# Softmax row sums from ones beside v, inverted over 128x576 on VectorE, in an fp32 attention and expert kernel

### What does this kernel compute?

```python
scores = np.where(mask, q @ k.T * scale, -1e9)     # mask: block of query >= block of key
scores = scores - np.max(scores, axis=-1, keepdims=True)
attn = np.exp(scores)
attn = attn / (np.sum(attn, axis=-1, keepdims=True) + 1e-09)
out = np.matmul(attn, v)
```

### Which lines change?

A buffer `v_one` holds the high part of v in 64 columns and ones in 64 more, so the high-v products give 128 rows: 64 of values and 64 that each hold the row sum. ACT moves the values to `xT` and the sums, with the epsilon added, to `den`, 128 partitions by 576. DVE takes the reciprocal of `den` once a pair and POOL multiplies `xT` by it (DVE for the last pair). The accumulated row sums, the small inversion, the widening and the turn of the inverse are gone. The order of the three products changes, and so do the banks of the turns. The diff, cut to what matters:

```diff
@@ -67,7 +67,7 @@
         k_lo = sb("k_lo", [P, 2, 2, SEQ], F32R)
-        v_hi = sb("v_hi", [P, 2, KT, HD], F32R)
+        v_one = sb("v_one", [P, 2, KT, 2 * HD], F32R)
         v_lo = sb("v_lo", [P, 2, KT, HD], F32R)
...
@@ -75,14 +75,13 @@
         neg_max = sb("neg_max", [P, 2, 9], F32)
-        row_sum = sb("row_sum", [P, 2, 9], F32)
-        row_inv = sb("row_inv", [P, 2, 9], F32)
-        inv_wide = sb("inv_wide", [P, 8, HD], F32)
+        eps = sb("eps", [P, 1], F32)
+        sb("line", [P, 24], F32)
         ident = const["ident"]
         mask_diag = sb("mask_diag", [P, MASK_BLOCK], F32R)
-        sb("line", [P, 16], F32)
         ahead_hi, ahead_lo = (sb(f"ahead_{n}", [P, DC, P], F32R) for n in ("hi", "lo"))
+        den = sb("den", [P, SEQ], F32)
         x_first = xT[:, :].rearrange("p (c t) -> p c t", c=DC)[:, :, 0:P]
...
@@ -229,11 +229,13 @@
                             base=0, pattern=[[0, MASK_BLOCK]], channel_multiplier=1).then_inc(consts, 1)
-            pool.wait_ge(consts, 6)
+            pool.wait_ge(consts, 8)
             g.affine_select(out=half_raw, in_=half_raw, compare_op=ALU.is_ge, fill=0.0,
                             channel_multiplier=MASK_BLOCK).then_inc(consts, 1)
-            pool.wait_ge(consts, 7)
+            pool.wait_ge(consts, 9)
+            g.tensor_copy(v_one[:, :, :, HD:2 * HD].rearrange("p h j d -> p (h j) d"),
+                          prob["C"][:, 0:HD].unsqueeze(1).broadcast_to([P, 2 * KT, HD])).then_inc(consts, 1)
             g.tensor_copy(half_sel[:, :], half_raw).then_inc(consts, 1)
...
@@ -258,11 +260,10 @@
-            def widen(p, b):
-                if not is_first(p):
-                    pool.wait_ge(spread, p)
+            def scale_out(p):
                 wait_alone(pool, inverted, p + 1, walked)
-                g.tensor_copy(inv_wide[:, :, :], row_inv[:, b, 0:8].unsqueeze(2).broadcast_to([P, 8, HD])).then_inc(widened, 1)
+                x = xT[:, bass.ds(p * SEQ, SEQ)]
+                g.tensor_tensor(x, x, den[:, :], ALU.mult).then_inc(out_scaled, 1)
...
@@ -271,12 +272,11 @@
             def pair(p, b, *weights):
-                if not is_first(p):
-                    widen(p - 1, 1 - b)
-                    pool.wait_ge(widened, p)
                 if has(p + 1):
-                    if not is_first(p):
-                        pool.wait_ge(v_split[1], p)
+                    if type(p) is int and p == 1:
+                        pool.wait_ge(v_split[1], 1)
+                    elif not is_first(p):
+                        pool.wait_ge(out_scaled, p - 1)
                     low_q(p + 1, 1 - b)
...
@@ -285,6 +285,8 @@
                 split_v(1, p)
+                if not is_first(p):
+                    scale_out(p - 1)
...
@@ -310,7 +311,7 @@
                     done = nc.scalar.activation(prob[u][:, c0:c0 + w], score[u][:, c0:c0 + w], ACT.Exp,
-                                                bias=neg_max[:, b, c:c + 1], accum_out=row_sum[:, b, c:c + 1])
+                                                bias=neg_max[:, b, c:c + 1])
                 done.then_inc(exped[u], 1)
...
@@ -319,14 +320,23 @@
+            def move(h, p, c0, c1, out, done):
+
+                nc.scalar.activation(den[HD * h:HD * h + HD, c0:c1], out[HD:P, 0:c1 - c0], ACT.Identity,
+                                                bias=eps[HD:P, 0:1])
+                nc.scalar.copy(xT[HD * h:HD * h + HD, bass.ds(p * SEQ + c0, c1 - c0)], out[0:HD, 0:c1 - c0]).then_inc(done, 1)
+
             def copy_lo(h, p):
                 act.wait_ge(pv_lo[h], p + 1)
-                nc.scalar.copy(xT[HD * h:HD * h + HD, bass.ds(p * SEQ, LOW)], o_lo[0:HD, 0:LOW]).then_inc(lo_copied, 1)
+                if not is_first(p):
+                    act.wait_ge(inverted, p)
+                move(h, p, 0, LOW, o_lo, lo_moved)
                 act.wait_ge(pv_hi[h], p + 1)
-                nc.scalar.copy(xT[HD * h:HD * h + HD, bass.ds(p * SEQ + LOW, SEQ - LOW)],
-                               o_hi[0:HD, 0:SEQ - LOW]).then_inc(hi_copied, 1)
+                if not is_first(p):
+                    act.wait_ge(out_scaled, p)
+                move(h, p, LOW, SEQ, o_hi, hi_moved)
...
@@ -419,31 +429,16 @@
-            def invert(p, b):
-
-                for u in UNITS:
-                    dve.wait_ge(exped[u], p + 1)
-                v.tensor_scalar(row_inv[:, b], row_sum[:, b], EPS, None, ALU.add).then_inc(eps_added, 1)
-                dve.wait_ge(eps_added, p + 1)
-                v.reciprocal(row_inv[:, b], row_inv[:, b]).then_inc(inverted, 1)
-
-            def scale_out(p, b):
-
-                dve.wait_ge(spread, p + 1)
-                dve.wait_ge(lo_copied, 2 * p + 2)
-                dve.wait_ge(hi_copied, 2 * p + 2)
-                x = xT[:, bass.ds(p * SEQ, 4 * P)]
-                v.tensor_tensor(x, t_bank("B", 1 - b), x, ALU.mult)
-                for h in (0, 1):
-                    x = xT[HD * h:HD * h + HD, bass.ds(p * SEQ + 4 * P, HD)]
-                    done = v.tensor_tensor(x, inv_tail[HD * h:HD * h + HD, HD * h:HD * h + HD], x, ALU.mult)
-                done.then_inc(out_scaled, 1)
+            def invert(p):
+
+                dve.wait_ge(lo_moved, 2 * p + 2)
+                dve.wait_ge(hi_moved, 2 * p + 2)
+                v.reciprocal(den[:, :], den[:, :]).then_inc(inverted, 1)
                 if back:
-                    invert(p - 1, 1 - b)
                     low("M1", p - 1, 1 - b)
...
@@ -458,7 +453,7 @@
                 if back:
-                    scale_out(p - 1, 1 - b)
+                    invert(p - 1)
                 row_max("M0", p + 1, 1 - b)
...
@@ -485,14 +480,16 @@
             low("M1", LAST, 1)
-            invert(LAST, 1)
-            scale_out(LAST, 1)
+            invert(LAST)
+            dve.wait_ge(inverted, PAIRS)
+            x = xT[:, LAST * SEQ:PAIRS * SEQ]
+            v.tensor_tensor(x, x, den[:, :], ALU.mult).then_inc(out_scaled, 1)
             before = {"L0": "C", "M0": "L1", "D": "M1", "C": "L0", "L1": "M0", "M1": "D"}
-            t_before = {"L0": ("L1", 1), "M0": ("M1", 1), "D": ("L0", 0), "C": ("M0", 0), "L1": ("C", 0)}
+            t_before = {"L0": ("L1", 1), "M0": ("M1", 1), "D": ("L0", 0), "C": ("M0", 0), "L1": ("D", 0), "M1": ("C", 0)}
...
@@ -509,8 +506,6 @@
                         pe.wait_ge(lo_ready["D"], p)
-                        if not (type(p) is int and p == 1):
-                            pe.wait_ge(out_scaled, p - 1)
                     for c0, c1 in ((0, 512), (512, SEQ)):
...
@@ -528,15 +523,9 @@
                 pe.wait_ge(exped[u], p + 1)
-                if u == "M1":
-                    if is_first(p):
-                        pe.wait_ge(lo_ready["D"], 1)
-                    else:
-                        pe.wait_ge(out_scaled, p)
-                else:
-                    unit, ago = t_before[u]
-                    if not (ago and is_first(p)):
-                        pe.wait_ge(lo_ready[unit], p + 1 - ago)
+                unit, ago = t_before[u]
+                if not (ago and is_first(p)):
+                    pe.wait_ge(lo_ready[unit], p + 1 - ago)
                 out = t_bank(u, b)
...
@@ -545,10 +534,11 @@
             def products(out, h, pieces, first, final):
-                steps = [(x, *s) for x in pieces for s in ((v_hi, pt_hi), (v_hi, pt_lo), (v_lo, pt_hi))]
-                for a, ((j, q0, q1, base), vs, ps) in enumerate(steps):
+                ways = ((v_one, 2 * HD, pt_hi), (v_lo, HD, pt_hi), (v_one, 2 * HD, pt_lo))
+                steps = [(x, *s) for x in pieces for s in ways]
+                for a, ((j, q0, q1, base), vs, m, ps) in enumerate(steps):
                     k = P if j < 4 else SEQ - 4 * P
-                    done = t.matmul(out[0:HD, q0 - base:q1 - base], vs[0:k, h, j, :],
+                    done = t.matmul(out[0:m, q0 - base:q1 - base], vs[0:k, h, j, :],
                                     ps[0:k, h, j * PT_STEP + q0:j * PT_STEP + q1],
...
@@ -567,19 +557,10 @@
                     if not (h == 0 and is_first(p)):
-                        pe.wait_ge(hi_copied, 2 * p + h)
+                        pe.wait_ge(hi_moved, 2 * p + h)
                     products(o_hi, h, [(j, LOW, SEQ, LOW) for j in (0, 1)], True, False)
                     products(o_hi, h, [(j, P * j, SEQ, LOW) for j in (2, 3, 4)], False, True).then_inc(pv_hi[h], 1)
-
-            def spread_inverse(p, b, unit):
-                pe.wait_ge(widened, p + 1)
-                pe.wait_ge(*unit)
-                out = t_bank("B", 1 - b)
-                for i in range(4):
-                    t.transpose(out[:, i * P:(i + 1) * P],
-                                inv_wide[:, 2 * i:2 * i + 2, :].rearrange("p h d -> p (h d)"), ident[:, :])
-                t.transpose(inv_tail, row_inv[:, b, 8:9].broadcast_to([P, P]), ident[:, :]).then_inc(spread, 1)
...
@@ -600,15 +581,13 @@
                 score_unit("L0", p + 1, 1 - b)
-                if back:
```

(26 more changed lines are left out.)

### What did one profiled run look like?

The page is one execution under the profiler, slowest core; times in us unless marked ns, Lnnn a source line. Parts: engine busy times, 40 slices in busy tenths (PEclk is TensorE's granted clock), DMA queues, the critical chain, the costliest instruction groups (busy, mean ns, idle before and its releaser), DMA issues.

```text
span 787.4 us, 15346 instructions
## 1 busy us (share of the span) xinstructions
PE 727.9 (92%) x4211; PEld 614.3 (78%) x4212; DVE 470.2 (60%) x1151; ACT 389.0 (49%) x831; POOL 242.2 (31%) x249
## 2 busy tenths in 40 slices
PE   5899999999998999999999999889999899999971
PEld 4788888888886888888888877668888788887851
DVE  4788788888866675757576765743512372616124
ACT  4778787888862324332232333254422472626246
POOL 2757566675744222442222211000100100000002
PEclk9999999999999999999999999999999999999995
DMA  6644536354303340211000001864711194536210
GB/s 163 149 123 122 149 96 162 102 144 125 93 16 122 111 133 15 80 40 53 13 16 25 13 28 55 266 247 159 269 55 41 59 310 161 175 117 211 91 43 4
DMA packets 37031, 85.77 MB, mean 109 GB/s; under 512 B 5296, under 2 KB 9392, under 8 KB 36976
## 3 DMA queue, kind: packets, MB, share of 16 engines
q1 hardware_dynamic: 32272, 73.51, 31.7%
q0 software_dynamic: 3680, 9.75, 3.2%
q10 hardware_dynamic: 1024, 1.88, 0.7%
HBM read 69.04 MB, written 18.44 MB: 111 GB/s over the span
## 4 chain that ended last, share of the span: by engine, by line
PE 60%; ACT 3%; issue 2%; DVE 2%; POOL 1%; ACTq 1%; DVEq 0%; POOLq 0%
PE score_ps L1588 13%; PE ffn_y_ps L1500 13%; PE score_ps L1620 12%; PE score_ps L1465 11%; PE ffn_g_ps L1515 2%; PE ffn_ct_ps L1489 2%; PE ffn_ct_ps L1603 2%; PE score_ps L1647 1%; PE score_ps L1661 1%; PE score_ps L1558 1%; PE ffn_g_ps L1509 1%; ACT moe_hid L1101 1%; DVE w_lo L1289 1%; ACT moe_ht_hi L1105 1%; ACT w_hi L1121 1%
## 5 line engine op out<-in xcount | busy, mean ns | idle before, releaser
L1015 POOL DMA_INDIRECT out<-moe_y,moe_token x27 | 30.3, 1121 | 256.2 <-ACT moe_y L1111 255.7
L1279 DVE TENSOR_TENSOR moe_ht_lo<-ffn_ct_ps,moe_ht_hi 128x1024 fp32r<-128x1024 f32 x27 | 33.0, 1223 | 83.4 <-ACT moe_ht_hi L1105 83.3
L319 ACT CAST att_pt_hi<-att_t_ps 128x512 fp32r<-128x512 f32 (+2 forms) x128 | 58.0, 479 | 43.1 <-PE att_t_ps L542 38.0
L403 DVE TENSOR_REDUCE att_neg_max<-score_ps 128x1 f32<-128x512 f32 (+3 forms) x112 | 58.0, 541 | 34.5 <-PE score_ps L518 21.5
L410 DVE TENSOR_TENSOR att_pt_lo<-att_t_ps,att_pt_hi 128x512 fp32r<-128x512 f32 (+2 forms) x128 | 66.6, 541 | 1.8 <-ACT att_pt_hi L319 1.4
L1588 PE MATMUL score_ps<-w_hi,moe_x_hi 128*128 x152 | 61.6, 405 | 3.6 <-DVE w_lo L1289 3.2
L1289 DVE TENSOR_TENSOR w_lo<-w_raw,w_hi 128x1024 f32 x48 | 55.6, 1220 | 15.2 <-ACT w_hi L1121 14.7
L1620 PE MATMUL score_ps<-w_hi,moe_ht_hi 128*128 x152 | 61.6, 405 | 2.3 <-DVE moe_ht_lo L1279 2.3
L979 POOL DMA_INDIRECT routed<-ffn_row,ffn_place_u x18 | 18.8, 1044 | 138.3 <-DVE ffn_place_u L1266 122.0
L1620 PE MATMUL score_ps<-w_hi,moe_ht_lo 128*128 x152 | 60.0, 395 | 0.0
L1620 PE MATMUL score_ps<-w_lo,moe_ht_hi 128*128 x152 | 60.0, 395 | 0.0
(11 more groups left out here) (277 smaller groups left out, 2039.4 us busy)
## 6 DMA issues: line engine op xcount, KB each, us to landing
w_raw<-in_w SPq DMA_DIRECT2D x64, 512.0 KB, 5.3
att_k_raw<-in_kT SPq DMA_DIRECT2D x30, 288.0 KB, 4.3
att_q_raw<-in_qT SPq DMA_DIRECT2D x30, 288.0 KB, 4.2
moe_x_row<-routed SPq DMA_DIRECT2D x25, 258.0 KB, 2.8
routed<-ffn_padding SPq DMA_DIRECT2D x20, 258.0 KB, 4.6
att_v_raw<-in_v SPq DMA_DIRECT2D x32, 160.0 KB, 3.2
att_w_raw<-in_w_in SPq DMA_DIRECT2D x8, 256.0 KB, 4.3
att_w_raw<-in_w_out SPq DMA_DIRECT2D x8, 256.0 KB, 4.2
```

What stands on the lines that cost most here:

```text
L319: done = nc.scalar.copy(dst(pt_hi), src)
L403: done = v.tensor_reduce(neg_max[:, b, c:c + 1], score[u][:, c0:c0 + min(P * (i + 1), SEQ)], AX_X, ALU.max, negate=True)
```

### How fast was the old version?

| | |
|---|---|
| three runs | 793.45, 788.89, 791.52 us; median 791.52 |
| the profiled execution | 789.45 us, its span 787.4 us |
| granted TensorE clock, whole span | 0.985 (1.00 in every 20 us stretch to 240 us) |
| whole span, busy | PE 727.9 (92%), DVE 470.2 (60%), ACT 389.0 (49%), POOL 242.2 (31%) us |
| 60 to 160 us (attention alone), busy | PE 95.5, PE weight load 86.2, DVE 83.1, ACT 81.0, POOL 64.1 us |
| small inversions, 16 in all | the first starts at 28.8, the last at 234.5 us: 13.7 us a pair |
| PE's waits from 40 to 160 us | for the low part: 3.0 us ahead of the values (9 times), 2.5 us ahead of the turned inverse (8 times) |

### Faster or slower?

The kernel now needs 4.4% more time.

The changed kernel took 827.4 us (median of 822.91, 827.72, 829.37, 827.14) against 791.8 us before (its three runs and a fourth of 792.02): a ratio of 1.0445, 95% interval 1.0423 to 1.0467. It is slower by about 36 us, inside the predicted range of 802 to 832, 13 us above the likeliest case. The profiled execution of the changed kernel is the fastest of its four (822.91 us, granted clock 0.982, 0.971 to 0.975 in the others), so its trace accounts for some 33 of these 36 us.

The account below looks back on a forecast made before the run. VectorE, loaded with the wide reciprocal, was taken to bound attention: a period near 15.1 us adds 21 us over 15 pairs, the last inversion about 2, so 791.5 + 23 = 814 us, range 802 to 832.

Parts of the forecast that it names:

- main reason: VectorE in attention: the reciprocal over 576 elements lifts its busy time from 11.4 to 13.7 us per pair, the whole old period.
- end of attention: Last inversion, ahead of the next stage: adds about 2 us.
- The length of the reciprocal: VectorE, each pair: 576 elements at 6.4 ns per further element take 3.8 us, in one uninterrupted block.
- TensorE waits for VectorE behind the block: TensorE's turn of L0 came 4.6 us after the scaling began; the reciprocal, maximum of M0 and low part of L1 take 5.3.
- The period: Attention pairs: VectorE's 13.7 us plus its waits on PE and ScalarE put it near 15.1 us, +1.4 x 15 = 21 us.
- TensorE's work comes out even: TensorE, each pair: dropping the inverse's five transposes saves 0.5 us, the wide v loads give it back.
- The wide loads: TensorE's 128-wide v loads: some 12 of 28 stand behind too short a matmul, costing 0.5 to 0.6 us per pair.
- ScalarE swaps nine accumulator reads for four moves, near even: ScalarE in attention: four moves replace nine accumulator reads, near even; no size in us given.
- The rival: VectorE's reciprocal streams near one element per ns, VectorE 0.8 us lighter per pair, kernel near 787 us; faster by over 0.5%: 0.07.

### Why was the prediction right, and which terms were mis-sized?

The prediction held in direction and range: 827.4 us measured, 814 forecast, 802 to 832 given. Its main reason held too. The main cause of the slowdown is the wide reciprocal on VectorE, 3.75 us in one block per pair. The trace puts 28.8 of the 34.8 us that are lost up to the next layer into the sixteen pairs, where the forecast had 21, and 6.0 into the end of attention, where it had 2. With the reciprocal alone replaced by a streaming pass of 0.46 to 0.90 us, 17.6 of these 28.8 us went. With the reciprocal alone added to the old kernel, that kernel took 833.1 instead of 791.4 us, at a clock a little lower.

- **The length of the reciprocal** was forecast from two narrow ones, 164 ns for one column and 215 for nine, as 3.8 us for 576 columns. It took 3.75 us. The slope between a piece of 256 and one of 320 columns (1731 and 2131 ns) is 6.25 ns per column. The Trainium skill, "VectorE: DVE Perf Modes", section "First, the fixed hardware budget", says that the hardware divides iteratively, with a repeat count of 8. The traces agree in kind, several cycles per element. If each repeat took one cycle of the page's 0.96 GHz, a column would take 8.3 ns, an estimate; 6.25 was measured, and the measurement decides.
- **TensorE waits for VectorE behind the block.** The forecast was that VectorE's maximum of M0 and low part of L1, which stand behind the reciprocal, would come too late for TensorE's turn of L0. They did: TensorE waits there 0.5 to 0.6 us in the earlier pairs and up to 1.2 us in the later ones, and not at all in the old kernel.
- **The period: a ring, and not VectorE's load.** The forecast was 15.1 us, from VectorE's busy time (13.7 us forecast, 13.5 measured per pair) and an allowance for waits. Measured were 15.6 us in the first half of the pairs and 16.2 in the second. That is the length of a ring: ScalarE runs 11.1 us nearly without a gap from the exponential of M0 to its last move of sums and values, then the reciprocal and the maximum of M0 behind it take 4.4 us until the next exponential of M0. With the reciprocal cut into 320 and 256 columns and the larger piece moved ahead, VectorE did the same work and the kernel took 812.2 us instead of 827.4. Its period was then 15.1 us, the length of a second ring: 9.2 us of VectorE with both pieces in them and 5.9 us of ScalarE. That this is the forecast figure is chance.
- **TensorE's work comes out even**: nearly. The wide loads were put at 0.5 to 0.6 us per pair; alone in the old kernel, with the changed order of products, they cost 7.3 us up to the last turn, 0.49 us per pair, and 5.8 us of the whole. What the removed transposes gave back was not run alone; TensorE's busy time per pair rose from 13.1 to 13.7 us.
- **The step that failed: "ScalarE swaps nine accumulator reads for four moves, near even".** The prediction gave no price for it. By the recorded lengths it is near even, nine reads of 0.20 us against four moves of 0.5. But the next instruction starts about 0.1 us after a read starts, so a read took only some 0.1 us of ScalarE's time, while the four moves (0.52, 0.52, 0.47 and 0.47 us) took 2.0. ScalarE's busy time per pair rose from 11.1 to 12.8 us, and all of it but the exponential of L0 and two high parts stands in the ring. That ScalarE's time counts there, the kernel shows by itself: from the ninth pair on ScalarE also scales weights, 0.6 us a pair, and the period grows by 0.6 us, from 15.6 to 16.2, where in the old kernel it stayed at 13.8 and with the reciprocal cut in two at 15.1.
- **What is left when the reciprocal is short** is 11.2 us in the pairs. The wide loads alone cost 7.3 us in the old kernel; whether they cost as much here is not shown. No run splits the rest among ScalarE's moves, the one buffer of sums and VectorE's low part of k, which took 1.91 us in that run against 1.35 in the old kernel.
- **The end of attention** was put at 2 us and took 6.0. The last pair's moves waited until the pair before it had been inverted and multiplied, because there is one buffer of sums; TensorE idled 2.1 us and then ran some 8 us at a mean granted clock of 0.57. With another buffer for the last pair alone the kernel took 822.5 us, TensorE's wait was 0.8 us, and the trace shows 2.4 us less at this place.
- **The rival**, a reciprocal that streams near one column per ns and a kernel near 787 us, is refuted by the 3.75 us. Even with a streaming pass in its place the pairs took 11.2 us more than before.

What stays open: a reordering that only moved one pair of ScalarE's moves behind the high parts of k and M0 took 830.9 us, no gain, which fits the ring, as they stay within it. No run shortened ScalarE's run itself.

### What carries over to other kernels?

Price a new wide instruction by the slope between two narrow ones of the same operation in the trace, and never by another operation's rate: 128 rows of 64-fold repeated sums cost 3.75 us to invert where 9 columns of distinct ones cost 0.22. Then look which engine runs without a gap between the instruction's result and its own next input; its run and the instruction add up to a ring, and the period is the longest ring, not the fullest engine. A stretch of the same kernel in which one engine has a little more to do is a free test: where the period grows by just that much, the engine is in the ring. To shorten a ring, move out of it the part of the work whose input is ready early: cutting the reciprocal in two gave 15 us back with the same work, until the next longest ring, 15.1 us, set the pace.

### What did the runs show of the hardware that was not expected?

- The record of an accumulator read (0.20 us) is not what it costs. Behind the exponential of M0 in the old kernel a read starts at 105.51 and the next exponential at 105.61.
- GpSimd's cast of 128x512 took 617 ns in the old kernel and 1638 ns in the changed one, its code unchanged. In the changed one it ran from 112.04 to 113.78 us, beside VectorE's low part of k (111.72 to 113.31), an operation with two inputs in SBUF, which itself rose from 1348 to 1546 ns. The Trainium skill, "GPSIMD Engine Reference", section "1. Specifications", says that GpSimd's SBUF interface is shared with VectorE and contended by instructions with two SBUF inputs; this pair of rows agrees. The cast did not set the pace: in the kernel with one pair of ScalarE's moves later it took 0.61 us (GpSimd's cast of v 1.66 us in its place), and the period was the same.

```profile
L258 POOL CAST w_hi<-att_w_raw 128x512 f32 x6 | 9.8, 1638 | 0.6 <-ACT att_w_raw L347 0.6
...
L429 DVE SCALAR_TENSOR_TENSOR att_k_lo<-att_k_raw,att_k_hi 128x1152 fp32r<-128x1152 f32 x7 | 10.8, 1546 | 0.0
```

- After 2.1 us of idle TensorE ran at the lower clock for most of 268 to 276 us, while in the pairs, with waits of up to 1.2 us, it kept 1.00. With the buffer of sums doubled for the last pair the clock stayed at 1.00 there and fell later, to 0.50 over 278 to 280 us, behind 3.7 us of idle. With the reciprocal added to the old kernel, where single waits reached 1.8 us, it was 0.85 to 0.91 in six of the nine stretches of 20 us from 60 to 240 us.
